# A hand-written order of work for ups 4 to 13 of block 0, with Sinkhorn's iterations among them

### Which function is being tuned?

```python
def _moe_ref(x, w_gate, w1, w2):           # x: attention's output, [2304, 512]
    N, D = x.shape
    E = w_gate.shape[1]                    # 8 experts, F = 1024
    logits = x @ w_gate
    logits = logits - logits.max()
    P = np.exp(logits)
    for _ in range(8):
        P /= P.sum(1, keepdims=True) + 1e-09
        P /= P.sum(0, keepdims=True) + 1e-09
        P *= N / E
    out = np.zeros((N, D), dtype=np.float32)
    for e in range(E):
        h = np.maximum(x @ w1[e], 0.0)
        out += P[:, e:e + 1] * (h @ w2[e])
    return out

def _moe2_ref(x, w1, w2, w3, w_out):
    h = np.maximum(np.maximum(x @ w1, x @ w2), x @ w3)
    return h @ w_out
```

### What does the change do?

The last part of the string FIRST is replaced: from the entry behind `w1a.5` (up 4) to the end (up 13), the same entries stand in another order. No entry is added or dropped, and no function of the kernel is touched, so every engine executes the same instructions with the same operands, in other places of its sequence. The products keep their order among themselves, and so do the downs, the corners, the weight splits (w1a, w1s; w2) and, on each engine, the steps of Sinkhorn's chain; what moves is how these sequences are interleaved. The diff re-wraps the whole string; the part in which entries move is shown.

```diff
         FIRST = """
...
-            load2.5 lo3.22 d2.1 lo3.21 a16 w1s.4 v17 d2.2 g17 a17 w2.4 w1a.5 m4.1 d3.3 gmax0 m4.5 d3.4 m4.2 d3.5 w1s.5 c4.11 m4.6
-            d3.0 lo4.11 load1.7 m4.3 c4.12 gmax1 gmax2 m4.7 c4.22 lo4.12 d3.1 m4.4 lo4.22 c4.21 lo4.21 d3.2 gmax3 rows0 gmax4 m5.1
-            m5.5 m5.2 c5.11 m5.6 load2.6 w1a.6 m5.3 c5.12 cols0 colsd0 d4.3 w2.5 d4.4 d4.5 m5.7 lo5.11 c5.22 rows1 lo5.12 d4.0
-            d4.1 lo5.22 load1.8 m5.4 d4.2 d5.3 c5.21 w1s.6 lo5.21 d5.4 d5.5 w1a.7 m6.1 d5.0 m6.5 w1s.7 colsd1 m6.2 c6.11 cols1
-            d5.1 m6.6 w2.6 m6.3 load2.7 m6.7 load1.9 rows2 cols2 lo6.11 c6.12 c6.22 colsd2 lo6.12 d5.2 m6.4 load2.8 m7.1 lo6.22
-            c6.21 m7.5 rows3 w1a.8 load2.9 d6.3 w1s.8 m7.2 cols3 lo6.21 colsd3 w2.7 c7.11 d6.4 lo7.11 m7.6 m7.3 rows4 m7.7 c7.12
-            c7.22 cols4 lo7.12 colsd4 w1a.9 lo7.22 d6.5 load1.10 m7.4 rows5 m8.1 c7.21 w1s.9 m8.5 m8.2 load2.10 d6.0 colsd5 cols5
-            c8.11 d6.1 rows6 d6.2 d7.3 m8.6 w2.8 cols6 colsd6 lo7.21 m8.3 lo8.11 rows7 c8.12 d7.4 d7.5 m8.7 c8.22 cols7 lo8.12
-            load2.11 colsd7 w1a.10 scale0 d7.0 m8.4 d7.1 m9.1 lo8.22 d7.2 scale1 scale2 m9.5 load1.11 scale3 load2.12 c8.21 m9.2
-            w2.9 c9.11 m9.6 lo8.21 scale4 m9.3 scale5 load1.12 d8.3 merge3 lo9.11 c9.12 d8.4 d8.5 w1s.10 m9.7 c9.22 lo9.12 merge4
-            d8.0 lo9.22 d8.1 m9.4 c9.21 w1a.11 d8.2 m10.1 m10.5 lo9.21 w1s.11 d9.3 m10.2 c10.11 m10.6 m10.3 m10.7 lo10.11 d9.4
-            d9.5 w2.10 c10.12 merge5 load1.13 c10.22 d9.0 w1a.12 lo10.12 d9.1 merge0 lo10.22 m10.4 d9.2 m11.1 d10.3 m11.5 m11.2
-            m11.6 c10.21 m11.3 w2.11 c11.11 m11.7 lo10.21 c11.12 lo11.11 c11.22 d10.4 d10.5 d10.0 lo11.12 m11.4 w1s.12 m12.1
-            lo11.22 m12.5 w1a.13 c11.21 m12.2 c12.11 d10.1 lo11.21 load1.14 load1.15 d10.2 w1s.13 m12.6 w2.12 m12.3 load2.13 d11.3
-            lo12.11 m12.7 c12.12 c12.22 d11.4 w1a.14 w1s.14 d11.5 d11.0 m12.4 c12.21 load2.14 m13.1 lo12.12 lo12.22 m13.5 w1a.15
-            w1s.15 m13.2 d11.1 lo12.21 d11.2 d12.3 c13.11 d12.4 m13.6 m13.3 load1.16 w2.13 d12.5 lo13.11 c13.12 m13.7 d12.0 c13.22
-            d12.1 d12.2 m13.4 lo13.12 lo13.22 c13.21 load2.15 merge1 lo13.21 load1.17 merge2
...
+            d2.1 lo3.21 a16 w1s.4 v17 d2.2 g17 a17 w2.4 w1a.5 d3.3 m4.1 gmax0 m4.5 d3.4 m4.2 gmax1 c4.11 m4.6 lo4.11 d3.5 m4.3
+            c4.12 w1s.5 d3.0 m4.7 gmax2 c4.22 lo4.12 load2.6 d3.1 lo4.22 m4.4 c4.21 lo4.21 w1a.6 d3.2 gmax3 rows0 m5.1 m5.5 d4.3
+            gmax4 m5.2 m5.6 cols0 m5.3 c5.11 c5.12 colsd0 load1.7 w1s.6 lo5.11 d4.4 lo5.12 w2.5 m5.7 d4.5 c5.22 d4.0 lo5.22 d4.1
+            d4.2 m5.4 c5.21 rows1 load2.7 w2.6 lo5.21 d5.3 d5.4 colsd1 m6.1 cols1 w1a.7 rows2 m6.5 m6.2 load1.8 d5.5 m6.6 c6.11
+            colsd2 lo6.11 cols2 w1s.7 m6.3 c6.12 load1.9 m6.7 load1.10 c6.22 rows3 d5.0 w1a.8 load1.11 d5.1 lo6.12 m6.4 lo6.22
+            m7.1 d5.2 c6.21 lo6.21 m7.5 m7.2 c7.11 cols3 colsd3 d6.3 m7.6 w2.7 m7.3 rows4 lo7.11 m7.7 c7.12 c7.22 cols4 lo7.12
+            d6.4 m7.4 colsd4 lo7.22 c7.21 d6.5 w1s.8 d6.0 lo7.21 m8.1 rows5 d6.1 m8.5 colsd5 rows6 m8.2 cols5 c8.11 m8.6 w1a.9
+            m8.3 d6.2 lo8.11 c8.12 d7.3 m8.7 w1s.9 load2.8 cols6 c8.22 colsd6 d7.4 load2.9 lo8.12 d7.5 rows7 m8.4 lo8.22 d7.0
+            colsd7 scale0 m9.1 cols7 scale1 load2.10 scale2 m9.5 load2.11 m9.2 scale3 w2.8 m9.6 c8.21 w1a.10 d7.1 c9.11 scale4
+            w1s.10 d7.2 scale5 lo8.21 m9.3 lo9.11 d8.3 d8.4 c9.12 load1.12 m9.7 d8.5 c9.22 merge3 lo9.12 w2.9 w1a.11 d8.0 d8.1
+            m9.4 lo9.22 m10.1 c9.21 m10.5 m10.2 m10.6 w1s.11 d8.2 lo9.21 d9.3 c10.11 d9.4 d9.5 d9.0 m10.3 c10.12 lo10.11 load1.13
+            m10.7 c10.22 d9.1 lo10.12 w2.10 m10.4 m11.1 c10.21 lo10.22 m11.5 m11.2 m11.6 lo10.21 w1a.12 w2.11 c11.11 m11.3 d9.2
+            d10.3 d10.4 w1s.12 m11.7 merge4 d10.5 c11.12 lo11.11 c11.22 d10.0 w1a.13 d10.1 m11.4 m12.1 load1.14 c11.21 lo11.12
+            w1s.13 m12.5 load2.12 lo11.22 d10.2 d11.3 m12.2 w1a.14 load2.13 c12.11 merge5 merge0 m12.6 m12.3 m12.7 w2.12 lo11.21
+            lo12.11 c12.12 c12.22 d11.4 lo12.12 d11.5 m12.4 d11.0 d11.1 merge1 lo12.22 c12.21 load1.15 m13.1 m13.5 d11.2 m13.2
+            w1s.14 load2.14 d12.3 d12.4 lo12.21 c13.11 m13.6 m13.3 lo13.11 w2.13 d12.5 load1.16 c13.12 m13.7 c13.22 d12.0 m13.4
+            d12.1 lo13.12 c13.21 lo13.22 load2.15 load1.17 w1a.15 d12.2 lo13.21 w1s.15 merge2
         """
```

More of the change, by code:

```diff
@@ L275, in build @@
         FIRST = """
[L276 to L287, removed]
@@ L288, in build @@
-            lv17 t16 a14 v15 e17 lo3.11 m3.3 g15 n17 d2.5 m3.7 c3.12 a15 v16 lo3.12 c3.22 t17 load1.6 d2.0 m3.4 w2.3 c3.21 g16
-            load2.5 lo3.22 d2.1 lo3.21 a16 w1s.4 v17 d2.2 g17 a17 w2.4 w1a.5 m4.1 d3.3 gmax0 m4.5 d3.4 m4.2 d3.5 w1s.5 c4.11 m4.6
-            d3.0 lo4.11 load1.7 m4.3 c4.12 gmax1 gmax2 m4.7 c4.22 lo4.12 d3.1 m4.4 lo4.22 c4.21 lo4.21 d3.2 gmax3 rows0 gmax4 m5.1
-            m5.5 m5.2 c5.11 m5.6 load2.6 w1a.6 m5.3 c5.12 cols0 colsd0 d4.3 w2.5 d4.4 d4.5 m5.7 lo5.11 c5.22 rows1 lo5.12 d4.0
@@ L304, in build @@
-            w1s.15 m13.2 d11.1 lo12.21 d11.2 d12.3 c13.11 d12.4 m13.6 m13.3 load1.16 w2.13 d12.5 lo13.11 c13.12 m13.7 d12.0 c13.22
-            d12.1 d12.2 m13.4 lo13.12 lo13.22 c13.21 load2.15 merge1 lo13.21 load1.17 merge2
+            lq0 lk0 lk1 s0 lq1 e0 lk2 load1.0 s1 n0 e1 lk3 lq2 n1 lq3 lq4 x7 s2 t0 w1a.0 lv0 x1 t1 lk4 lq5 v0 e2 lg0 hA0 s3 g0 e3
+            n2 n3 lv1 lv2 s4 lk5 a0 lk6 v1 lk7 w1s.0 x2 g1 x2 t2 e4 s5 a1 t3 n4 v2 load2.0 e5 n5 lq6 x2 g2 lk8 s6 tT10 w2.0 lv3 a2
+            v3 lk9 x2 g3 lq7 lA0 t4 tT20 lq8 t5 s7 lv4 e6 lq9 hA2 a3 load1.1 v4 lv5 lq10 lv6 n6 x3 g4 hT20 tT11 tT21 hT11 load2.1
@@ new lines, in build @@
+            a4 load1.2 tT30 x1 v5 lT11 tT41 g5 hT41 hA1 t6 tT40 tT12 lq11 h220 lq12 a5 tT32 lq13 tT22 s8 lA1 hT32 lA2 hT22 v6 hT21
+            lk10 e7 s9 lT21 hT10 lv7 lT10 m0.1 tT42 lT22 hT40 h222 lT41 e8 m0.2 lv8 lT32 l222 h221 lv9 g6 a6 hT12 lk11 tT31 lv10
+            l220 hT31 n7 m0.5 lT12 hT30 l221 lT20 c0.11 lT31 lT30 lT40 hT42 n8 lo0.11 load1.3 lq14 t7 m0.6 lq15 lk12 lk13 m0.3
+            c0.12 lT42 load2.2 e9 m0.7 c0.22 t8 lo0.12 v7 m0.4 lo0.22 lk14 d0.3 s10 w1a.1 c0.21 lk15 g7 w1s.1 lo0.21 load2.3 e10
@@ new lines, in build @@
+            d0.4 s11 lv11 n9 m1.1 d0.5 m1.5 w1a.2 a7 v8 m1.2 c1.11 m1.6 lo1.11 w1s.2 m1.3 m1.7 c1.12 t9 g8 e11 c1.22 lo1.12 d0.0
+            w2.1 lo1.22 a8 m1.4 w1a.3 c1.21 n10 lo1.21 d0.1 v9 s12 lv12 n11 m2.1 d0.2 m2.5 load2.4 lq16 m2.2 c2.11 d1.3 lk16
+            load1.4 lq17 w2.2 g9 m2.6 t10 a9 d1.4 s13 lo2.11 lk17 v10 e12 m2.3 e13 g10 c2.12 lv13 n12 d1.5 m2.7 a10 w1s.3 c2.22
+            lo2.12 t11 s14 n13 d1.0 load1.5 m2.4 t12 lo2.22 s15 e14 v11 d1.1 c2.21 g11 lv14 e15 t13 lv15 lo2.21 s16 a11 m3.1 n14
@@ new lines, in build @@
+            m3.5 v12 n15 m3.2 g12 e16 d1.2 a12 c3.11 v13 t14 d2.3 lv16 w1a.4 g13 m3.6 n16 t15 a13 v14 d2.4 g14 s17 lv17 t16 a14
+            v15 e17 lo3.11 m3.3 g15 n17 d2.5 m3.7 c3.12 a15 v16 lo3.12 c3.22 t17 load1.6 d2.0 m3.4 w2.3 c3.21 g16 load2.5 lo3.22
+            d2.1 lo3.21 a16 w1s.4 v17 d2.2 g17 a17 w2.4 w1a.5 d3.3 m4.1 gmax0 m4.5 d3.4 m4.2 gmax1 c4.11 m4.6 lo4.11 d3.5 m4.3
+            c4.12 w1s.5 d3.0 m4.7 gmax2 c4.22 lo4.12 load2.6 d3.1 lo4.22 m4.4 c4.21 lo4.21 w1a.6 d3.2 gmax3 rows0 m5.1 m5.5 d4.3
```

### What does the profiler show before the change?

How to read it: one execution, slowest core, us unless ns; L and a number is a source line. 1 busy time by engine, 2 the same in 40 slices (tenths; PEclk the granted TensorE clock), 3 DMA queues, 4 the chain that set the end, 5 groups by cost and what they waited for, 6 DMA issues and landing times.

```text
span 1875.5 us, 28822 instructions
## 1 busy us (share of the span) xinstructions
PE 1861.1 (99%) x10537; PEld 1670.9 (89%) x10537; DVE 1061.0 (57%) x1770; ACT 778.9 (42%) x1424; POOL 1210.8 (65%) x1234
## 2 busy tenths in 40 slices
PE   8999999999999999999999999999999999999999
PEld 7888888888899998888888888999888888888898
DVE  7647755555556665555555555666555555555655
ACT  5443343333335444333333334454433333333442
POOL 6756576666656967666666666696666666666673
PEclk9999999999999999999999999999999999999999
DMA  7531132222122222212222222223122222212210
GB/s 271 162 90 65 57 91 79 68 68 68 68 68 90 68 84 79 69 66 69 66 69 66 67 69 78 90 79 102 57 68 68 68 68 68 68 68 68 79 46 34
DMA packets 111307, 146.58 MB, mean 78 GB/s; under 512 B 5568, under 2 KB 74944, under 8 KB 110912
## 3 DMA queue, kind: packets, MB, share of 16 engines
q1 hardware_dynamic: 111168, 144.74, 24.1%
HBM read 136.86 MB, written 7.86 MB: 77 GB/s over the span
## 4 chain that ended last, share of the span: by engine, by line
PE 96%; DVE 3%; issue 1%; ACT 0%; DMA 0%; SPq 0%; POOL 0%; DVEq 0%
PE banks L1145 16%; PE banks L1146 16%; PE banks L1147 15%; PE banks L1170 15%; PE banks L1169 15%; PE banks L1168 15%; PE banks L1072 1%; PE banks L1087 1%; PE banks L1192 0%; PE banks L1059 0%; DVE m_sb L929 0%; PE banks L1096 0%; DVE h_sb L916 0%; DVE banks L896 0%; DMA q_t<-in_q 0%
## 5 line engine op out<-in xcount | busy, mean ns | idle before, releaser
L965 DVE SCALAR_TENSOR_TENSOR acc<-banks,prob,acc 128x512 f32<-128x512 f32 x510 | 380.8, 747 | 503.9 <-PE banks L1170 502.6
L1145 PE MATMUL banks<-xc,w1c 128*128 128x384 f32 x1594 | 537.9, 337 | 2.6 <-DVE xc L872 1.1
L1146 PE MATMUL banks<-xc,w1c 128*128 128x384 f32 x1594 | 536.9, 337 | 0.0
L1147 PE MATMUL banks<-xc,w1c 128*128 128x384 f32 x1594 | 534.5, 335 | 0.0
L665 POOL TENSOR_TENSOR w1c<-w_sum,w1c 128x512 fp32r<-128x512 f32 x246 | 314.7, 1301 | 299.6 <-ACT w1c L724 299.5
L1170 PE MATMUL banks<-w2c,h_sb 128*128 128x512 f32 (+1 forms) x1274 | 501.7, 394 | 0.0
L1169 PE MATMUL banks<-w2c,h_sb 128*128 128x512 f32 (+1 forms) x1274 | 499.4, 392 | 0.0
L1168 PE MATMUL banks<-w2c,h_sb 128*128 128x512 f32 (+1 forms) x1274 | 496.3, 390 | 1.8 <-DVE acc L958 1.0
L774 ACT ACTIVATE h_sb<-banks 128x384 fp32r<-128x384 f32 x384 | 188.4, 491 | 624.3 <-DVE banks L890 225.7
L671 POOL TENSOR_TENSOR w2c<-raw,w2c 128x512 fp32r<-128x512 f32 x210 | 267.6, 1296 | 210.2 <-ACT w2c L730 210.2
L1145 PEld LDWEIGHTS banks<-xc,w1c 128*128 128x128 f32 x1594 | 299.7, 188 | 37.3 <-DVE banks L896 5.4
(11 more groups left out here) (102 smaller groups left out, 1650.3 us busy)
## 6 DMA issues: line engine op xcount, KB each, us to landing
raw<-in_moe_w SPq DMA_DIRECT2D x219, 512.0 KB, 4.4
q_t<-in_q SPq DMA_DIRECT2D x18, 256.0 KB, 5.2
k_t<-in_k SPq DMA_DIRECT2D x18, 256.0 KB, 5.2
rows_v<-in_v SPq DMA_DIRECT2D x18, 256.0 KB, 4.5
raw<-in_moe_w_out SPq DMA_DIRECT2D x9, 512.0 KB, 3.7
out<-acc SPq DMA_DIRECT2D x17, 256.0 KB, 4.5
x_dram<-x_ring SPq DMA_DIRECT2D x12, 256.0 KB, 4.0
xr<-x_dram SPq DMA_DIRECT2D x2, 1536.0 KB, 6.5
```

The source lines that it names most:

```text
L965: return nc.vector.scalar_tensor_tensor(row, y, prob[:, m, e:e + 1], row, ALU.mult, ALU.add)
L1145: nc.tensor.matmul(dst, w_hi, xs[:, kt, HI, :], start=opens and kt == 0, stop=False, skip_group_check=True)
L1146: nc.tensor.matmul(dst, w_hi, xs[:, kt, LO, :], start=False, stop=False, skip_group_check=True)
L1147: last = nc.tensor.matmul(dst, w_lo, xs[:, kt, HI, :], start=False, stop=kt == 1, skip_group_check=True)
```

### How long did it take before?

| | |
|---|---|
| time, median of 3 runs (lowest to highest) | 1875.31 us (1875.04 to 1877.55) |
| profiled execution: its own time / span | 1877.26 us / 1875.5 us |
| granted TensorE clock (1.0 is full speed) | 0.999 |
| TensorE matmuls, busy | 1861.1 us (99%), 10537 instructions |
| VectorE, busy | 1061.0 us (57%), 1770 instructions |
| ScalarE, busy | 778.9 us (42%) |
| GpSimd, busy | 1210.8 us (65%) |
| chain that ended last | PE 96%, DVE 3%, issue 1% |

### Did it help?

Change in run time: -0.2%.

The changed kernel takes 1872.31 us (median of 11 runs, 1870.65 to 1874.58) against 1875.33 us before (median of 11, 1874.92 to 1878.18). The ratio is 0.998, with a 95% interval from 0.9971 to 0.9989: a gain of 2.1 to 5.4 us. The medians are 3.0 us apart, 0.16%. The profiled execution took 1872.33 us, with a span of 1870.5 us.

The account below looks back on a forecast made before the run. The prediction took TensorE to bound the kernel, in the rewritten stretch as everywhere else. It subtracted the two waits, 1875.3 - 2.1 = 1873.2 us, with a range from 1871.2 to 1875.8 us.

Parts of the forecast that it names:

- most: The most the prediction could find in the rewritten stretch: some 4 to 5 us, giving 1870.8 us.
- the 2.3 us of reported idle time: TensorE's idle time from 150 to 300 us, 1.44 + 0.75 + 0.11 us, claimed as all the change can win.
- both reported waits: TensorE's 1.4 us before Sinkhorn's small matmul (VectorE's column sum) and 0.7 us before a down (bank to be emptied).
- The term of 2.1 us: Both waits taken off TensorE's path by the new order, subtracted from 1875.3 us.
- both waits come from VectorE's queue: One cause claimed: VectorE fullest here, 39.22 and 34.91 of 50 us; one small Sinkhorn step took 1.36, later 0.34 us.
- The strongest way to the other side: Slow small steps, 1 us longer, fall elsewhere; four or five reach TensorE, adding some 4 us: 1879 us; slower side 0.07.
- An order that leaves the chain more room: More room ahead of each small Sinkhorn matmul should take both waits off TensorE's path, 2.1 us.

### Why was the prediction right, and too small in one term?

The prediction was 1873.2 us, with a range from 1871.2 to 1875.8 us and 0.82 for "within 0.2%". The time was 1872.31 us, 3.0 us below the kernel before by the medians; the ratio of 0.998 (0.9971 to 0.9989) lies at the edge of 0.2% and allows a gain of 2.1 to 5.4 us. So the time was well inside the range, but which side of 0.2% it fell on was close, and the forecast gave the other side only 0.11. The prediction's own "most", 1870.8 us, lies below the range that it stated.

The main cause of the measured outcome: the matmuls of TensorE no longer stand and wait for VectorE in the part where Sinkhorn's iterations run. From the first product of up 3 to that of up 18 the changed kernel needs 250.83 us instead of 254.86. The gaps between matmul starts that went are 1.60 us in front of the Sinkhorn matmul of iteration 4, 0.93 us at the down behind that of iteration 7, 0.64 us in three later places, and, by difference, 0.9 us in small ones.

- **That all there is to win is TensorE's lost time in the rewritten part, since no instruction is added or removed: right, but not as it was counted.** Behind up 18 both kernels take the same time within 0.25 us; but the gain of 4.03 us is more than the 2.3 us of reported idle time that the prediction gave as the limit.
- **That both reported waits go: right.** Neither is in the trace after, and TensorE is busy for 50.00 of 50 us in each stretch from 150 to 300 us.
- **The term of 2.1 us: too small.** It was taken from reported idle time, 1.4 and 0.7 us. Matmuls overlap, so idle time is counted from the modelled end of the one before (0.33 to 0.39 us long, 0.17 to 0.23 us apart), and every gap is reported some 0.16 to 0.18 us too short, or not at all when it is smaller. Read from the starts, the same two gaps are 2.53 us and the whole stretch gave back 4.03 us. The prediction named this effect and put some 4 to 5 us as the most that could be found, but left it out of the sum, on the ground that part of it would come back or be lost. Nearly all came, and none was lost.
- **That both waits come from VectorE's queue, with small steps at 1.36 or 0.34 us: right, but the cause of the two lengths was not named.** It is GpSimd. How full VectorE is says little: from 150 to 200 us it was busy for 39.22 of 50 us before and 38.11 after, when neither wait was there. In the kernel before, the three steps ahead of the longest wait took 1.36, 0.48 and 1.03 us while GpSimd made low parts of weights; with two entries of weight work moved away from them in the old order, and the orders of TensorE and VectorE untouched, they took 0.31, 0.17 and 0.31 us and the wait of 1.60 us was gone. With the same weight work put back on these steps in the new order they took 1.03, 0.22 and 1.04 us and TensorE waited 0.45 us.
- **The strongest way to the other side, long forms that fall on other steps and reach TensorE: it did not happen in this change, but it is real.** In the old order with the two weight entries moved, long forms fell on steps of iterations 5 to 7 (0.83, 1.05 and 1.05 us instead of 0.31, 0.31 and 0.45), two new gaps of 0.41 and 0.52 us opened, and only 0.84 us of the 1.6 us stayed as gain. With the new places for all weight work but the old places for all other steps of the first half (to about 220 us), the kernel took 1879.58 us against 1876.50 before. There the losses were not the long forms alone: TensorE lost 1.39 us behind ScalarE, which stood in front of weight work placed too early in its queue, and 1.19 us to weights that came late.
- **"An order that leaves the chain more room": only half of it.** With the new second half of the order (from about 220 us) behind all of them, the stretch gained 0.57 us with the old first half, 1.40 us with only the steps in their new places, -3.37 us with only the weight work in its new places, and 4.03 us with both. The gain belongs to neither alone. The gap of 1.60 us became 0.73 us with only the steps moved, 0.45 us with only the weight work moved, and went with both; the gap of 0.93 us behind iteration 7's matmul stayed with the weight work alone, and gave way to one of 0.70 us in front of that matmul with the steps alone. At the longest wait the new order has one other VectorE instruction among the chain's steps instead of three, and GpSimd is idle there. The 24 steps that GpSimd can lengthen were 6.2 us over their short forms before and 2.1 us after.

The Trainium skill, "SBUF — State Buffer", section "Who interferes with whom", says that VectorE and GpSimd share one pair of this memory's ports as an exclusive lock, which whoever starts first holds for the whole instruction, that a VectorE instruction with two inputs in this memory, or a `tensor_scalar` in its fast form, contends for it, and that `tensor_reduce` never does. The traces agree: the step of 1.36 us that began at 182.45 us ended at 183.81 us, 0.16 us after the end of the first of GpSimd's two L665 instructions (183.65 us, by its own record, half way through the merged row of 2.61 us from 182.35 us), while the reduction at 187.65 us took 0.41 us amid GpSimd's work and its sisters in free time 0.43 to 0.45 us.

What stays open: which single entries of the second half close its gaps, which moved down or step takes the gap of 0.93 us away, and what the 0.9 us in small gaps are due to.

### What carries over to other kernels?

When a busy engine's work overlaps, measure its gaps from start to start; here reported idle time showed 2.3 of the 4.0 us that could be won. Where VectorE's small memory-to-memory steps form a chain that TensorE waits for, look at what GpSimd does at that moment before giving the chain more room, and place the two together: a step costs 0.3 us when it meets an idle GpSimd and up to 1.4 us when it meets one of its instructions, and one side alone won less or lost: 1.40 us gained with only the steps moved, 3.37 us lost with only the weight work moved, 4.03 us gained with both. In a queue of loads that runs in order, a load that waits for a late consumer holds up those behind it: with one load left in its old place, TensorE waited 2.8 us for other weights.

### What did the runs show of the hardware that was not expected?

- A lengthened step ends shortly after the GpSimd instruction that it meets: beside GpSimd instructions of 0.7 to 1.3 us the 0.31 us steps took up to 1.4 us, and the 0.17 us step up to 1.05 us. In the kernel before, the lengthened 0.31 us steps all ended 0.16 to 0.17 us after the end of a GpSimd instruction, and the lengthened 0.17 us steps 0.03 to 0.04 us after; where two GpSimd instructions stood back to back, the step came between them. Steps that read a matmul bank (0.16 us for 8 columns, 0.55 us for 384) and reductions kept their lengths under the same overlap.
- A gap of 2.8 us in TensorE's work was followed by 3.4 us at half clock (granted 0.66 over the 5 us from 260 to 265 us), at 0.32 instead of 0.17 us per 384 columns: some 1.6 us on top of the gap. The gap of 1.6 us in the kernel before was followed by full clock (1.00 from 190 to 200 us).
